# Gated linear attention in chunks: within-chunk products with the values as the weights, and another order of the first groups

### Which function is being tuned?

```python
def _attn_ref(q, k, v, i_gate, f_gate, o_gate):          # (B, H, S, D) = (4, 8, 768, 40)
    ...
    for t in range(S):
        kt, vt, qt = (k[:, :, t], v[:, :, t], q[:, :, t])
        m_new = np.maximum(f_gate[:, :, t] + m, i_gate[:, :, t])
        f_stab = np.exp(f_gate[:, :, t] + m - m_new)
        i_stab = np.exp(i_gate[:, :, t] - m_new)
        m = m_new
        C = f_stab[:, :, None, None] * C + i_stab[:, :, None, None] * np.einsum('bhd,bhe->bhde', vt, kt)
        n = f_stab[:, :, None] * n + i_stab[:, :, None] * kt
        h_tilde = np.einsum('bhde,bhe->bhd', C, qt)
        nq = np.einsum('bhd,bhd->bh', n, qt)[:, :, None]
        denom = np.maximum(np.abs(nq), 1.0)
        o = 1.0 / (1.0 + np.exp(-o_gate[:, :, t]))
        y[:, :, t] = o * h_tilde / denom
    ...
def reference(**kwargs):
    ...
    x = np.ascontiguousarray(attn_out.transpose(0, 2, 1, 3)).reshape(B * S, H * D)   # 3072 x 320
    x = _moe_ref(x=x, **moe_kwargs)           # soft mixture, 8 experts of 4 slots, 320 -> 1024 -> 320
    return _moe2_ref(x=x, **moe2_kwargs)      # 8 experts over all tokens, weights by 8 normalisations of rows and columns
```

### Which lines change?

The product within a chunk is made the other way round: a head's 64 columns of the values array are the weights, and the 128 columns of `wts` move. The result has the values' columns on the partitions, two heads in one 128-row column of a bank; ScalarE copies it to SBUF (`copy_vT`), and four transposes turn it back (`turn_back`). The exponents are spread with all 128 rows of `a_rows`, of which ScalarE has zeroed those of the other batch entries (`pick_batch`), and both halves go through one bank, one after the other. The output gate is exp(-o), one activation for each group, and y is the sum times 1 / ((1 + exp(-o)) max(|n q|, 1)), with the reciprocal over all 320 columns. ScalarE copies the first chunk's sums and states. The loads of the first groups, the scans and splits of phases 1 and 2, and the columns' transposes stand elsewhere in the order; `keep_busy` runs nine times instead of six at the start and once instead of twice in each of the first four groups.

```diff
-    ps_cum = [shaped(bank[a], PAIRS * T, "s (n t) -> s n t", t=T) for a in range(2)]
+    ps_cum = shaped(bank[0], PAIRS * T, "s (n t) -> s n t", t=T)
+    ps_vT = shaped(bank[1], PAIRS * T, "e (n t) -> e n t", t=T)
     ps_qk = [shaped(bank[2 + a], PAIRS * T, "s (n t) -> s n t", t=T) for a in range(2)]
-    ps_intra = bank[4][:, 2 * D1:2 * D1 + H * D1].rearrange("t (h e) -> t h e", e=D1)
+    ps_intra = bank[4][:, :].rearrange("t (h e) -> t h e", e=LOW)[:, :, LOW - D1:LOW]
...
-        sp.wait_ge(sem("pads_zero"), 1)
-        load_group(0)
+        for i in range(2):
+            sp.wait_ge(sem("pads_zero"), i + 1)
+            load_group(i)
         load_gate(sp, 0, T, S)
+        sp.wait_ge(sem("pads_zero"), SLOTS)
+        load_group(2)
         load_o(0)
-        sp.wait_ge(sem("pads_zero"), SLOTS)
-        for i in range(1, SLOTS):
-            load_group(i)
...
+        def exp_gate(i):
+
+            act.wait_ge(sem(f"o_in{over_phases(i // B)}"), 16)
+            o = x[:, tile_of(i), :]
+            act.activation(o, o, ACT.Exp, scale=-1.0).then_inc(sem("gate_exp"), 1)
...
+        def pick_batch(i):
+
+            b, c = place(i)
...
+            act.activation(a_one[i % 2][:, :], a_rows[:, c * T:(c + 1) * T].bitcast(F32), ACT.Copy, scale=batch_mask[:, b:b + 1])\
+               .then_inc(sem("batch_picked"), 1)
...
+        def copy_vT(i):
+
+            act.wait_ge(sem("within_done"), i + 1)
+            if i >= 1:
+                act.wait_ge(sem("sums_ready"), i)
+            act.activation(vT[:, :, :], ps_vT, ACT.Copy).then_inc(sem("vT_ready"), 1)
...
-            if i == 9:
-                open_gates(2)
             if i >= 6 and i % B == 2:
                 copy_logits((i - 6) // B)
+            if i == 1:
+                split_gates(1)
+            if i + 3 < NG:
+                pick_batch(i + 3)
+            exp_gate(i)
+            copy_vT(i)
+            if i < B:
+                copy_first(i)
+            if i == 2:
...
-        def spread(i):
-
-            b, c = place(i)
-            rows = slice(32 * b, 32 * b + 32)
-            if c == 0 and b == 0:
-                pe.wait_ge(sem("rows_split"), 2)
+        def spread(i, a):
...
-            for a in range(2):
-                if i >= 1:
-                    pe.wait_ge(sem("exp_ready"), 2 * (i - 1) + a + 1)
-                pe.matmul(ps_cum[a], a_rows[rows, c * T:(c + 1) * T], cum_of[c % 2][rows, a * PAIRS:(a + 1) * PAIRS, :],
-                          start=True, stop=True).then_inc(sem("cum_spread"), 1)
+            if i or a:
+                pe.wait_ge(sem("exp_ready"), 2 * i + a)
+            pe.matmul(ps_cum, a_one[i % 2][:, :], cum_of[c % 2][:, a * PAIRS:(a + 1) * PAIRS, :],
+                      start=True, stop=True).then_inc(sem("cum_spread"), 1)
...
-            for h in reversed(range(H)):
-                v1 = PAIRS * KW + (h + 1) * D1
-                last = pe.matmul(bank[4][:, h * D1:(h + 3) * D1], wts[i % 2][:, h % 2, h // 2, :],
-                                 nt[i % SLOTS][:, v1 - 3 * D1:v1], start=True, stop=True)
+            if i >= 1:
+                pe.wait_ge(sem("vT_ready"), i)
+            for n in range(PAIRS):
+                for a in range(2):
+                    end = PAIRS * KW + (2 * n + a + 1) * D1
+                    last = pe.matmul(ps_vT[LOW * a:LOW * a + LOW, n, :], nt[i % SLOTS][:, end - LOW:end], wts[i % 2][:, a, n, :],
+                                     start=True, stop=True)
+            last.then_inc(sem("within_done"), 1)
+
+        def turn_back(i):
+
+            pe.wait_ge(sem("vT_ready"), i + 1)
+            for n in range(PAIRS):
+                last = pe.transpose(bank[4][:, n * P:(n + 1) * P], vT[:, n, :], ident[:, :])
             last.then_inc(sem("sums_ready"), 1)
...
-        keep_busy(pe, 6, bank[7])
+        keep_busy(pe, 9, bank[7])
...
         for i in range(NG):
-            if i + 2 < NG:
-                spread(i + 2)
+            if i == 7:
+                pe.wait_ge(sem("ea_ready"), 2)
+                pe.wait_ge(sem("eal_ready"), 2)
+            if i + 2 < NG and i != 2:
+                spread(i + 2, 0)
             if i + 1 < NG:
                 scores(i + 1)
+            if i + 2 < NG and i != 2:
+                spread(i + 2, 1)
...
             if i < B:
-                keep_busy(pe, 2, bank[4])
+                keep_busy(pe, 1, bank[4])
             across(i)
+            if i == 6:
+                pe.wait_ge(sem("exp_ready"), 2 * (i + 3))
+                turn_columns(2, bank[0])
             within(i)
             share(i)
-            if i == 1:
-                pe.wait_ge(sem("gate_c"), 3)
...
             if i == 2:
...
+                spread(i + 2, 0)
+                turn_columns(1, bank[5])
+                spread(i + 2, 1)
             if i >= 2:
                 turn_x(i - 2)
+            turn_back(i)
...
         def sums(i):
...
+            grow = ea[:, c, b * H:(b + 1) * H].unsqueeze(2).to_broadcast([P, H, D1])
+            dve.tensor_tensor(numden[i % 2][:, :, :], ps_inter, grow, ALU.mult).then_inc(sem("inter_scaled"), 1)
+            dve.wait_ge(sem("inter_scaled"), i - B + 1)
+            dve.tensor_tensor(numden[i % 2][:, :, :], ps_intra, numden[i % 2][:, :, :], ALU.add).then_inc(sem("sums_read"), 1)
...
         def normalize(i):
...
-            dve.reciprocal(absden[:, :], absden[:, :]).then_inc(sem("absden_ready"), 1)
...
-            dve.tensor_tensor(scaled_num[i % 2][:, :, :], numden[:, :, 0:D], absden[:, :].unsqueeze(2).to_broadcast([P, H, D]), ALU.mult)\
-               .then_inc(sem("num_scaled"), 1)
+            dve.scalar_tensor_tensor(scale[i % 2][:, :, :], x[:, tile_of(i), :].rearrange("p (h d) -> p h d", d=D), 1.0,
+                                     absden[:, :].unsqueeze(2).to_broadcast([P, H, D]), ALU.add, ALU.mult).then_inc(sem("gate_weighed"), 1)
+            dve.wait_ge(sem("gate_weighed"), i + 1)
+            dve.reciprocal(scale[i % 2][:, :, :], scale[i % 2][:, :, :]).then_inc(sem("scale_ready"), 1)
 
         weigh(0)
-        gates_split(1)
         for i in range(NG):
             if i + 1 < NG:
                 weigh(i + 1)
             if i == 0:
-                gates_scan(2)
...
+                gates_scan(1)
+                shift_bias(1)
+                last_columns(1)
+            if i == 1:
+                rows_of_sums(1)
+                rows_of_biases(1)
+            if i == 2:
+                scan_max(2)
+                add_before(2)
             if i == 3:
-                gates_split(2)
+                shift_input(2)
+                shift_forget(2)
+            if i == 4:
+                scan_sum(2)
+                shift_bias(2)
+                last_columns(2)
+            if i == 6:
+                rows_of_sums(2)
+                rows_of_biases(2)
...
+            grow_state(i)
             sums(i)
-            grow_state(i)
             normalize(i)
```

More of the change, by code:

```diff
@@ L82, in pipeline @@
     vw = [put(f"vw{i}", [P, PAIRS, 2, D1], F32) for i in range(2)]
-    scaled = put("scaled", [P, H, D1], F32)
-    numden = put("numden", [P, H, D1], F32)
-    scaled_num = [put(f"scaled_num{i}", [P, H, D], F32) for i in range(2)]
+    numden = [put(f"numden{i}", [P, H, D1], F32) for i in range(2)]
+    scale = [put(f"scale{i}", [P, H, D], F32) for i in range(2)]
     absden = put("absden", [P, H], F32)
@@ L88, in pipeline @@
     state_dec = put("state_dec", [P, PAIRS, 2, D1], F32)
+    vT = put("vT", [P, PAIRS, T], F32)
     w2_bytes = FJ * DM * 4
@@ L118, in pipeline @@
     parity = put("parity", [P, 2], F32)
+    batch_mask = put("batch_mask", [P, B], F32)
     assert cursor[0] <= zone_t
@@ L127, in pipeline @@
     lmax4 = put("lmax4", [P, B * NSLOT], F32)
+    a_one = [put(f"a_one{i}", [P, T], F32R) for i in range(2)]
     assert NTOK * 4 - 2 * NE * STEP * 4 - NE // 2 * STEP3 * 4 >= cursor[0] - zone_t
@@ L324, in fade_state @@
             pool.wait_ge(sem("state_ready"), i)
-            if i == B:
-                pool.wait_ge(sem("eal_ready"), 1)
+            if i % B == 0 and c in (1, 3):
+                pool.wait_ge(sem("eal_ready"), c // 2 + 1)
             fade = eal[:, c - 1, PAIRS * b:PAIRS * b + PAIRS].unsqueeze(2).unsqueeze(3).to_broadcast([P, PAIRS, 2, D1])
@@ L332, in open_out @@
             g = tile_of(i)
-            phase = over_phases(i // B)
-            pool.wait_ge(sem("num_scaled"), i + 1)
-            pool.wait_ge(sem("sig_ready"), phase + 1)
+            pool.wait_ge(sem("scale_ready"), i + 1)
             y = x[:, g, :].rearrange("p (h d) -> p h d", d=D)
-            pool.tensor_tensor(y, scaled_num[i % 2][:, :, :], y, ALU.mult).then_inc(sem("y_ready"), 1)
+            pool.tensor_tensor(y, numden[i % 2][:, :, 0:D], scale[i % 2][:, :, :], ALU.mult).then_inc(sem("y_ready"), 1)
         def spread_rows(c):
@@ L363, in attention_act, with copy_first, split_gates @@
     def attention_act(act):
[L364 to L369, removed]
+        def exp_gate(i):
```

(199 more changed lines are left out.)

37 lines of the change are left out of this document (15 added, 22 removed).

### Where does the old version spend its time?

The page is one execution under the profiler, slowest core; times in us unless marked ns, Lnnn a source line. Parts: engine busy times, 40 slices in busy tenths (PEclk is TensorE's granted clock), DMA queues, the critical chain, the costliest instruction groups (busy, mean ns, idle before and its releaser), DMA issues.

```text
span 996.7 us, 19103 instructions
## 1 busy us (share of the span) xinstructions
PE 978.8 (98%) x7253; PEld 919.3 (92%) x7253; DVE 522.9 (52%) x1085; ACT 316.0 (32%) x645; POOL 173.1 (17%) x162
## 2 busy tenths in 40 slices
PE   5999999999999999999999999999999999999998
PEld 3688887579899999999999999999999999999997
DVE  4777775336564544544444444454444444444454
ACT  2335222023233333333333333333333333333332
POOL 3377752133004300030002002100300030000000
PEclk7999999999999999999999999999999999999999
DMA  6687769892000100100020002000200020000111
GB/s 172 193 254 211 198 214 332 311 315 76 1 1 16 59 0 0 54 22 0 0 74 0 0 0 74 0 0 0 74 0 0 0 74 0 0 1 21 40 39 60
DMA packets 23677, 71.95 MB, mean 72 GB/s; under 512 B 3600, under 2 KB 7440, under 8 KB 21584
## 3 DMA queue, kind: packets, MB, share of 16 engines
q1 hardware_dynamic: 23344, 70.94, 22.7%
q10 hardware_dynamic: 288, 0.39, 0.1%
HBM read 63.72 MB, written 3.93 MB: 68 GB/s over the span
## 4 chain that ended last, share of the span: by engine, by line
PE 96%; DVE 2%; DMA 1%; issue 0%; POOL 0%; SPq 0%; ACT 0%; DVEq 0%; POOLq 0%
PE bank L776 23%; PE bank L774 23%; PE bank L775 23%; PE bank L764 9%; PE bank L511 4%; PE bank L459 2%; PE bank L503 2%; PE bank L429 1%; PE bank L446 1%; DMA gate<-in_gates 1%; PE bank L1027 1%; PE bank L474 1%; PE bank L987 1%; PE bank L1006 1%; PE bank L524 1%; PE bank L484 1%
## 5 line engine op out<-in xcount | busy, mean ns | idle before, releaser
L788 DVE SCALAR_TENSOR_TENSOR h_lo<-bank,h_hi 128x384 fp32r<-128x384 f32 x512 | 285.4, 558 | 365.6 <-ACT h_hi L783 365.1
L775 PE MATMUL bank<-w_lo,h_hi 128*128 128x320 f32 x1536 | 475.1, 309 | 0.0
L776 PE MATMUL bank<-w_hi,h_lo 128*128 128x320 f32 x1536 | 474.7, 309 | 0.0
L774 PE MATMUL bank<-w_hi,h_hi 128*128 128x320 f32 x1536 | 474.7, 309 | 0.0
L783 ACT ACTIVATE h_hi<-bank 128x384 fp32r<-128x384 f32 x512 | 251.3, 491 | 511.1 <-PE bank L764 511.1
L774 PEld LDWEIGHTS bank<-w_hi,h_hi 128*128 128x128 f32 x1536 | 289.3, 188 | 0.0
L776 PEld LDWEIGHTS bank<-w_hi,h_lo 128*128 128x128 f32 x1536 | 289.2, 188 | 0.0
L775 PEld LDWEIGHTS bank<-w_lo,h_hi 128*128 128x128 f32 x1536 | 288.8, 188 | 0.0
L764 PE MATMUL bank<-cT,a_buf 128*128 (+1 forms) x512 | 174.4, 341 | 0.0
L764 PEld LDWEIGHTS bank<-cT,a_buf 128*128 128x128 f32 x512 | 96.0, 187 | 4.0 <-issue 3.8
L1316 DVE SCALAR_TENSOR_TENSOR acc<-bank,prob,acc 128x320 f32 (+1 forms) x171 | 92.5, 542 | 2.9 <-PE bank L776 2.9
(11 more groups left out here) (175 smaller groups left out, 481.5 us busy)
## 6 DMA issues: line engine op xcount, KB each, us to landing
s_w<-in_s_w SPq DMA_DIRECT2D x8, 1280.0 KB, 7.9
raw<-in_m_w SPq DMA_DIRECT2D x8, 1280.0 KB, 6.0
nat<-in_nat SPq DMA_DIRECT2D x24, 372.0 KB, 4.7
s_w<-in_s_w SPq DMA_DIRECT2D x16, 512.0 KB, 6.3
m_w<-in_m_w SPq DMA_DIRECT2D x8, 1024.0 KB, 15.2
qk<-in_qk_t SPq DMA_DIRECT2D x48, 160.0 KB
out<-acc SPq DMA_DIRECT2D x8, 480.0 KB, 2.8
s_w<-in_s_w SPq DMA_DIRECT2D x8, 256.0 KB, 6.4
```

The costliest lines, as they stand in the source:

```text
L774: pe.matmul(dst, h_hi[j % HBUF][:, cols], w2_hi[par][:, j, :], start=j == 0, stop=False)
L775: pe.matmul(dst, h_hi[j % HBUF][:, cols], w2_lo[par][:, j, :], start=False, stop=False)
L776: last = pe.matmul(dst, h_lo[j % HBUF][:, cols], w2_hi[par][:, j, :], start=False, stop=j == FJ - 1)
L788: dve.scalar_tensor_tensor(h_lo[j % HBUF][:, :], bank[6 + j % 2][:, 0:TB], 0.0, h_hi[j % HBUF][:, :].bitcast(F32), ALU.max, ALU.subtract). ...
```

### What were the times without the change?

| what | value |
|---|---|
| median of 3 runs | 997.21 us (997.01 to 998.16) |
| the profiled execution: its own time, its span | 998.44 us, 996.7 us |
| PE busy, weight loads busy | 978.8 us (98%), 919.3 us |
| DVE, ACT, POOL busy | 522.9, 316.0, 173.1 us |
| chain that ended last, by engine | PE 96%, DVE 2%, DMA 1% |
| DMA | 71.95 MB, mean 72 GB/s |

### What happened to the run time?

Slower: a run takes 2.7% more time than it did.

The changed kernel takes 1024.04 us (median of 4 runs, 1022.84 to 1025.6) against 997.58 us: 1.0271 times the time before, 95% interval 1.0259 to 1.0284. It is 26.5 us slower.

A forecast was written before the change was run, and what follows sets the result against it. The prediction took TensorE to bound the attention and summed 5 us (settled groups) + 4 (ones) + 3 (scans) - 3 (waits) = 9 us gained. It expected 988.5 us, between 980 and 999, with 0.77 for faster by over 0.2%.

The forecast's parts named there:

- the change counts by TensorE's own order: Attention, about 34 to 163 us: TensorE bounds it, the chain of waits stepping from one matmul to the next.
- about 3 us of waits: Loss set against the gains: fuller VectorE in groups 1 to 6, a stop at group 6, uncovered transposes in first groups.
- The gain in the settled groups: Attention's settled groups: some 0.25 us saved in each, 5 us over 20 groups.
- The products with the values staying: Products within the chunk, values as weights: from 1.82 to about 1.1 us a group, 0.7 less.
- the strongest counter-case: Output halves don't overlap, products stay at 1.85 us: 12 us lost against 5 from the start, about 1004 us; slower: 0.15.
- Turning back: Four transposes after the products within the chunk in each group: a cost of 0.64 us.
- The spread over 128 rows: Spread of the exponents in each settled group, 0.66 us before: may save 0.15 us.
- The gain at the start: First groups: 4 us from ones and some 3 us from scans, with about 3 us of waits against them.
- 4 us from ones: First four groups: one run of ones less in each, where two runs took 1.98 us on the chain.
- 3 from scans: Start: VectorE's second split and later phase's scans no longer ahead of the sum releasing the second group, some 3 us.

### Why was the prediction wrong?

The forecast was 988.5 us; the kernel takes 1024.04 us, 26.5 us more than before.

**The main cause is VectorE's reciprocal over 320 columns in every group.** It takes 2153 ns where the reciprocal of the 8 denominators took 203 ns. With that one instruction cut to 8 columns, so that 312 columns were left uninverted, and nothing else touched, the changed kernel took 993.85 us: 30 us less. Put on the kernel before by itself, the new gate with this reciprocal took 1028.03 us, 30 us more. Between 100 and 140 us VectorE is busy for 36.0 of 40 us, against 29.5 before. The work of VectorE for a group comes to 5.97 us in a row with no idle time, TensorE's to 5.33 us where the reciprocal is cut, so VectorE sets the pace: it reaches the weighing of the next group's scores only behind the reciprocal, TensorE's products wait for the weighing, and at the end of the attention the last group's reciprocal stands in the open, 2.17 us of the chain of waits. From the products of group 22 to the end of the attention it is 21.48 us, 17.27 us with the reciprocal cut and 16.32 us in the kernel before, so the reciprocal is 4.2 of the 5.2 us lost there.

**The step that failed** is the one that took it as given that the change counts by TensorE's own order, with VectorE as no more than "about 3 us of waits" in the first groups. That TensorE bound the kernel before was right; that it would go on doing so was not worked out. The sum held no term for the division, though the profile had VectorE's rows and the diff the 320 columns: VectorE was busy for 29.5 of 40 us, 4.1 us of each 5.53-us group, so some 1.4 us was all that could be added, an estimate. The reciprocal added 1.95 us, by these traces.

**The clock came on top.** Where TensorE stopped, its granted clock fell from 1.00 of full speed to a mean of 0.66 in some stretches of 10 us, between its two levels of 2.4 and 1.2 GHz. With a run of ones added in every group from the fifth on, the clock stayed at 1.00 from 100 to 140 us and the kernel took 1018.17 us, 6 us less than the change. From group 7 to 22 alone it was 5.7 us less in the traces (95.92 against 101.66), with what the ones cost in it. So of the 26.5 us the lower clock in settled groups is worth about 6, an estimate. It comes with the waits: with the reciprocal cut to 8 columns the clock was 1.00 from 60 to 180 us with no ones added.

**The gain in the settled groups was right, in part by luck.** Forecast were 0.25 us a group; with the reciprocal out of the way it was 0.34 (5.33 against 5.67 us). In the changed kernel with the former gate and its division over 8 columns, which leaves nothing out, it was 0.22 from group 10 to 22 (5.41 against 5.63 us). The products with the values staying went from 1.82 to 1.02 us (1.1 forecast). In the trace their instructions start in pairs, 5 to 8 ns apart and mostly about 110 ns from pair to pair, where before one alone had started every 112 ns. So the two halves do overlap, and the strongest counter-case, that they don't, did not come. The Trainium skill's page "TensorE: Matmul & The Clock Gate", section "Why this matters for your kernels", says that matmuls with few output rows, each in its own column group, gain like those with few input rows, which run at the same time; its figures are for 32 output rows. The trace agrees for 64, with 1.02 us for eight products. Turning back took 0.57 us (0.64 forecast). The spread over 128 rows saved nothing: 0.24 and 0.47 us against 0.66. So in a plain group of the chain the terms that were forecast come to 0.18 us. The rest came from two that had no term, the state's share (0.31 against 0.44 us) and the product with the running state (0.85 against 1.05 us). The prediction's own terms, 0.7 less 0.64 and 0.15 more, are 0.21 and not 0.25, and 997.2 less its 9 us is 988.2 and not 988.5; neither slip matters here.

**The gain at the start didn't come.** Forecast were 4 us from ones, 3 from scans and 3 lost to waits; group 4 begins 1.2 us later than before (55.55 against 54.36). In the trace of the run with ones added only from the fifth group on, whose first groups are the same, it begins at 53.04, so the loss itself is not certain; the 4 us are missing in both. The term that was mis-sized is the waits: between 20 and 60 us TensorE's waits in the timeline add up to 8.1 us, 5.35 for the copy ahead of turning back and 2.77 for the exponents that now go through one bank. In the kernel before it was 1.3 us once group 0 had begun. Group 0 does begin 7.2 us earlier (21.25 against 28.44). Then ScalarE stands until 25.0 us for the load of o, with the copy for TensorE's transposes behind it, 3.4 us of idle time, and the mean clock is 0.67 to 0.76 from 20 to 50 us, where the kernel before had 0.57 until 30 us and 1.00 from there. With exp(-o) moved behind the copies (and the 8-column reciprocal) that wait fell to 0.4 us and group 1 came 4.8 us earlier, but later waits grew, to 7.8 us in all between 20 and 60 us, the clock was 0.81 and 0.84 from 60 to 80 us, and the median was 998.76 us, no better than before the move. So the waits are shown; how much of the loss is theirs and how much the clock's is left open.

### What carries over to other kernels?

When work moves between engines, add up each engine's time for one round of the loop, before and after, and not only that of the engine that bounds it: the headroom of the next one is the limit of what may be added. A division is to be kept on the small operand: folding it with the gate over the full tile replaced one VectorE multiplication (0.65 us) by another (0.49 us) and made the reciprocal 1.95 us longer. And a wait that is removed is worth what the next one leaves of it: with the copy put ahead of the operation that waits for a load, one wait fell from 3.9 to 0.4 us, the sum of TensorE's waits only from 8.1 to 7.8 us.

### What did the runs show of the hardware that was not expected?

VectorE's reciprocal costs 6.25 ns for each further column ((2153 - 203) / 312), while 128x320 against 128x8 in the scalar_tensor_tensor operations is 0.49 against 0.17 us, about 1.0 ns a column. The Trainium skill's page "VectorE: DVE Perf Modes", section "First, the fixed hardware budget", calls the reciprocal an iterative division with a repeat count of 8. It gives no time; the six-fold cost is this case's measurement, and no run shows how it comes about.

One and the same kernel, with the reciprocal over 8 columns, exp(-o) behind the copies and the ones of before, took 992.0 to 992.6 or 998.2 to 999.8 us in a row of ten runs, with mean granted clocks of 0.995 and 0.986 to 0.990: differences of 7 us that no edit explains go with the clock. The first four groups show it too: the run with ones added from the fifth group on is the changed kernel up to there, yet its group 4 began at 53.04 us and not at 55.55, with a mean clock of 0.87 and not 0.77 from 20 to 60 us. So a difference of 2.5 us at the start is within what two traces of the same instructions show.

VectorE's operations on 8 columns took 0.17 us in some groups and 0.50 to 0.78 us in others; what slowed them was not tried.
